# Token sums of the first group over the last two expert pairs, in the memory that staged the weight units

**Profile.** How to read it: one execution, slowest core, us unless ns; L and a number is a source line. 1 busy time by engine, 2 the same in 40 slices (tenths; PEclk the granted TensorE clock), 3 DMA queues, 4 the chain that set the end, 5 groups by cost and what they waited for, 6 DMA issues and landing times.

```text
span 919.4 us, 15295 instructions
## 1 busy us (share of the span) xinstructions
PE 888.5 (97%) x5008; PEld 722.6 (79%) x5008; DVE 494.2 (54%) x1349; ACT 352.8 (38%) x823; POOL 138.0 (15%) x234
## 2 busy tenths in 40 slices
PE   8999999989999989999999969999999999999996
PEld 6787878764888878878888858888888888888875
DVE  7778787857544436634442673455625546245530
ACT  6777767744222214422221441223422224222221
POOL 4112222233132221022000100000200001100012
PEclk9999999999999999999999979999999999999999
DMA  4534444276614444745332325540424502155201
GB/s 149 179 113 134 157 134 157 92 243 242 210 46 149 149 151 160 269 148 180 129 119 103 91 92 182 198 160 5 156 103 161 218 22 92 46 197 203 81 35 60
DMA packets 38802, 126.79 MB, mean 138 GB/s; under 512 B 5504, under 2 KB 12464, under 8 KB 35120
## 3 DMA queue, kind: packets, MB, share of 16 engines
q1 hardware_dynamic: 22944, 76.60, 24.2%
q0 software_dynamic: 8992, 26.80, 8.5%
q10 hardware_dynamic: 6768, 22.29, 6.7%
HBM read 87.63 MB, written 38.04 MB: 137 GB/s over the span
## 4 chain that ended last, share of the span: by engine, by line
PE 51%; DVE 2%; ACT 1%; issue 0%; POOL 0%; DVEq 0%; ACTq 0%
PE bank L909 9%; PE bank L911 9%; PE bank L910 9%; PE bank L758 7%; PE bank L760 7%; PE bank L759 7%; PE bank L787 1%; PE bank L872 1%; DVE w_lo L1681 1%; DVE t_lo L1854 0%; PE bank L753 0%; ACT t_hi L1280 0%; DVE gT_lo L1925 0%; DVE t_raw L1846 0%; DVE t_raw L1848 0%
## 5 line engine op out<-in xcount | busy, mean ns | idle before, releaser
L1313 ACT ACTIVATE snap<-bank 128x512 f32<-128x512 f32 x81 | 48.4, 598 | 194.3 <-PE bank L911 194.3
L909 PE MATMUL bank<-t_hi,slot 128*128 128x512 f32 x216 | 84.5, 391 | 0.0
L910 PE MATMUL bank<-t_lo,slot 128*128 128x512 f32 x216 | 84.5, 391 | 0.0
L911 PE MATMUL bank<-t_hi,slot 128*128 128x512 f32 x216 | 84.5, 391 | 0.0
L758 PE MATMUL bank<-w_hi,hT_hi 128*128 128x512 f32 x192 | 77.4, 403 | 2.6 <-DVE w_lo L1681 2.6
L758 PE MATMUL bank<-w_hi,xT_hi 128*128 128x512 f32 x192 | 76.6, 399 | 3.2 <-DVE xT_lo L1707 3.2
L759 PE MATMUL bank<-w_lo,hT_hi 128*128 128x512 f32 x192 | 76.2, 397 | 0.0
L760 PE MATMUL bank<-w_hi,hT_lo 128*128 128x512 f32 x192 | 76.0, 396 | 0.0
L1436 DVE CUSTOM_DVE_ANT_0 masked<-bank,masks 128x264 f32<-128x264 f32 (+1 forms) x192 | 67.2, 404 | 15.8 <-PE bank L672 15.0
L760 PE MATMUL bank<-w_hi,xT_lo 128*128 128x512 f32 x192 | 75.0, 391 | 0.0
L759 PE MATMUL bank<-w_lo,xT_hi 128*128 128x512 f32 x192 | 74.8, 390 | 0.0
(11 more groups left out here) (256 smaller groups left out, 1803.7 us busy)
## 6 DMA issues: line engine op xcount, KB each, us to landing
slot<-w_units SPq DMA_DIRECT2D x19, 1792.0 KB, 7.4
w_units<-slot ACTq DMA_DIRECT2D x9, 1792.0 KB, 6.8
w_sb<-in_moe_w SPq DMA_DIRECT2D x5, 2048.0 KB, 10.2
xr<-x_sorted POOLq DMA_DIRECT2D x28, 256.0 KB, 3.1
y_dense<-y POOLq DMA_DIRECT2D x26, 256.0 KB, 4.7
v_in<-in_v_p SPq DMA_DIRECT2D x16, 384.0 KB, 3.0
yr<-y_dense SPq DMA_DIRECT2D x12, 512.0 KB, 4.5
kT<-in_k_t SPq DMA_DIRECT2D x15, 400.0 KB, 5.2
```

What stands on the lines that cost most here:

```text
L909: pe.matmul(bank[to][:, :], a_hi, t_hi_of[:, c, :], start=first and c == 0, stop=False, skip_group_check=True)
L910: pe.matmul(bank[to][:, :], a_hi, t_lo_of[:, c, :], start=False, stop=False, skip_group_check=True)
L911: mm = pe.matmul(bank[to][:, :], a_lo, t_hi_of[:, c, :], start=False, stop=c == 1, skip_group_check=True)
L1313: act.activation(snap[k][:, :], bank[2 + 3 * (s % 2)][:, :], ACT.Copy).then_inc(snap_kept, 1)
```

**Starting point.**

| what | value |
|---|---|
| median of 3 runs | 922.11 us (921.18 to 923.57) |
| the profiled execution, its own time | 921.43 us |
| its span in the profile | 919.4 us |
| TensorE busy | 888.5 us, 97% of the span |
| VectorE busy | 494.2 us, 54% |
| ScalarE busy | 352.8 us, 38% |
| mean granted TensorE clock | 0.991 |

**Computes.**

```python
for e in range(E):                       # 8 experts, D 512, F 1024
    mask = e_idx == e
    h = np.maximum(x[mask] @ w1[e], 0.0)
    out[mask] = gate_w[mask, None] * (h @ w2[e])
...
h = np.maximum(np.maximum(x @ w1, x @ w2), x @ w3)   # 512 -> 768
return (h @ w_out).astype(np.float32)                # 768 -> 512
```

**Change tried.** The staging buffers of the weight units become tiles of their own below the experts' raw weights, and `turned`, which holds the sums and blocks of the tokens, lies over them. Parts 0 and 1 of the first group are turned and summed in the pair before the last, parts 2 and 3 in the last, the third ahead of the first `down` product and the fourth between the two. All units are stored, each a pair later, and all three slots of the ring are loaded once the last pair's `up` products have been read. `P1` waits for the low parts of the blocks only. The loads of `x` rows are issued ahead of the stores of `y`.

```diff
-        slot = [sb(ctx, f"slot{i}", [P, 2, 7, 2, P], F32R) for i in range(2)]
         expert_raw = ExitStack()
+        stage = [sb(expert_raw, f"stage{i}", [P, 2, 7, 2, P], F32R) for i in range(2)]
...
-        t_hi = sb(three, "t_hi", [P, 4, 2, HN], F32R)
-        slot.append(sb(three, "slot2", [P, 2, 7, 2, P], F32R))
-        z_a = sb(three, "z_a", [P, HN])
+        turned = sb(three, "turned", [P, 2, 14, 2, 2 * P], F32R)
+        o_a = sb(three, "o_a", [P, 2, DM])
         gT_hi = sb(three, "gT_hi", [P, F3C, 2 * HN], F32R)
         snap = [sb(three, f"snap{i}", [P, HN]) for i in range(3)]
+        z_a = sb(three, "z_a", [P, HN])
+        slot = [sb(three, f"slot{i}", [P, 2, 7, 2, P], F32R) for i in range(3)]
         z_sum = [z_a, sb(three, "z_b", [P, HN])]
...
-            return s >= 2 if s < NU else s % NU >= 3
+            return s < NU or s % NU >= 3
...
+        def block_of(k):
+            return turned[:, :, k, :, :]
+        def blocks_at(k, n, q):
+            return turned[:, q // 2, k:k + n, :, (q % 2) * P:(q % 2 + 1) * P]
...
+            sp.wait_ge(ups_done, 1)
+            sp.wait_ge(ends_ready, 1)
+            loaded = sp.value_load(n_tiles[0:1, 3:4], min_val=32, max_val=16 * (TMAX // 2 + 1))
             stored = sp.value_load(n_tiles[0:1, 2:3], min_val=32, max_val=16 * TMAX)
-            sp.wait_ge(experts_done, 1)
+            sp.wait_ge(x_loaded[0], loaded)
             sp.wait_ge(w_stored, 16 * NU + 16)
...
+                if k == 1:
+                    pool.memset(stage[0][:, :, :, :, :].rearrange("p a b c n -> p (a b c n)").bitcast(F32), 0.0).then_inc(w_unit_made, 1)
...
+            def load_next(j):
+
+                pool.wait_ge(x_turned, j - 1)
+                load_x(row_of(j), j % 2)
+
+            store_y(0, 0, 0, True)
+            load_next(4)
+            store_y(1, 1, P)
+            for i in range(1, SURE - 1):
+                load_next(2 * i + 3)
                 if i == 1:
                     pool.wait_ge(marks_made, 1)
                     pool.wait_ge(pos_out_ready, 1)
                     pool.wait_ge(dense_ready, 1)
                 for t in range(3 * (i - 1), min(3 * i, NT)):
                     scatter_marks(t)
+                load_next(2 * i + 4)
                 store_pair(i)
...
-                def pair(i):
+                def pair(i, first=False, second=False):
+                    if second:
+                        pe.wait_ge(b_lo_made, 2)
                     up(i, 0)
                     up(i, 1)
                     turn_h(i, 0)
                     turn_h(i, 1)
                     turn_x(i + 1, 0)
+                    if first:
+                        pe.wait_ge(hT_lo_made, 4 * i + 2)
+                        turn_y(0, 0)
                     pe.wait_ge(y_kept, 2 * i + 1)
                     down(i, 0, 7)
+                    if first:
+                        pe.wait_ge(hT_lo_made, 4 * i + 4)
+                        turn_y(0, 1)
                     down(i, 1, 0)
...
                 def last(i):
+                    if i == SURE:
+                        pe.wait_ge(b_lo_made, 2)
                     up(i, 0)
                     up(i, 1)
                     turn_h(i, 0)
                     turn_h(i, 1)
-                    turn_y(0, 0)
-                    pe.wait_ge(hT_lo_made, 4 * i + 2)
-                    turn_y(0, 1)
+                    if i == SURE - 1:
+                        pe.wait_ge(hT_lo_made, 4 * i + 2)
+                        turn_y(0, 0)
+                        pe.wait_ge(hT_lo_made, 4 * i + 4)
+                        turn_y(0, 1)
+                    turn_y(0, 2)
                     pe.wait_ge(y_kept, 2 * i + 1)
                     down(i, 0, 7)
                     pe.wait_ge(hT_lo_made, 4 * i + 4)
-                    turn_y(0, 2)
                     turn_y(0, 3)
                     down(i, 1, 0)
...
-                        pe.matmul(bank[to][:, :], a_hi, t_hi_of[:, c, :], start=first and c == 0, stop=False, skip_group_check=True)
-                        pe.matmul(bank[to][:, :], a_hi, t_lo_of[:, c, :], start=False, stop=False, skip_group_check=True)
-                        mm = pe.matmul(bank[to][:, :], a_lo, t_hi_of[:, c, :], start=False, stop=c == 1, skip_group_check=True)
+                        pe.matmul(out_of, a_hi, block_of(hi)[:, :, c, :], start=first and c == 0, stop=False, skip_group_check=True)
+                        pe.matmul(out_of, a_hi, block_of(lo)[:, :, c, :], start=False, stop=False, skip_group_check=True)
+                        mm = pe.matmul(out_of, a_lo, block_of(hi)[:, :, c, :], start=False, stop=c == 1, skip_group_check=True)
...
-                    seven(s, "P1", bank_of(s, 0), A11, b_hi[:, B11, :, :], b_lo[:, B11, :, :], True)
+                    seven(s, "P1", bank_of(s, 0), A11, B_HI + B11, B_LO + B11, True)
...
+                    pe.wait_ge(b_lo_made, 4 * g + 4)
+                    p1(s_0)
                     pe.wait_ge(t_made, 4 * g + 4)
-                    if g == 0:
-                        pe.wait_ge(w_unit_made, NU + 1)
-                    p1(s_0)
                     p5(s_0)
...
+                def pair_until_turned(i, p=None, n=None):
+                    if n is None and i == SURE - 1:
+                        act.wait_ge(y_stored, 16 * FIRST_TILES)
+                        load_y(act, 0, 0)
                     flag_1 = first_of(2 * i + 1)
                     split_w1(2 * i + 1, flag_1, lambda: keep_xT(i, 1))
+                    if n is not None:
+                        store_unit(p, n - 1)
+                        load_raw(p, n)
+                    elif i == SURE - 1:
+                        store_unit(FP, -1)
...
+                    elif i == SURE - 1:
+                        act.wait_ge(w_unit_made, NU + 1)
+                        act.wait_ge(w_stored, 16 * NU + 16)
+                        for q in (0, 1):
+                            turned_hi(0, q)
+                            sums_hi(0, q)
+                        load_y(act, 0, 1)
...
                 def last(i):
                     flag_1 = pair_until_turned(i)
-                    for q in (0, 1):
-                        turned_hi(0, q)
-                        sums_hi(0, q)
+                    if i == SURE - 1:
+                        act.wait_ge(w_unit_made, NU + 1)
+                        act.wait_ge(w_stored, 16 * NU + 16)
+                        for q in (0, 1):
+                            turned_hi(0, q)
+                            sums_hi(0, q)
+                        load_y(act, 0, 1)
+                    turned_hi(0, 2)
                     split_w2(2 * i + 1, flag_1)
-                    for q in (2, 3):
-                        turned_hi(0, q)
-                        sums_hi(0, q)
+                    sums_hi(0, 2)
+                    turned_hi(0, 3)
+                    sums_hi(0, 3)
...
+                    elif i == SURE - 1:
+                        combine(0, 0)
                     keep_y(i, 0, 7)
+                    if n is None and i == SURE - 1:
+                        combine(0, 1)
                     keep_y(i, 1, 0)
...
+                def combine_lows(g, q):
+                    a, b = (bank[n][:, :].rearrange("p (c n) -> p c n", n=P) for n in turn_banks(g, q))
+                    b22 = b[:, 2:4, :]
+                    n = 4 * g + q
+                    dve.tensor_tensor(blocks_at(B_LO + B11, 2, q).rearrange("p a c n -> p (a c) n"), a,
+                                      blocks_at(B_HI + B11, 2, q).rearrange("p a c n -> p (a c) n").bitcast(F32), ALU.subtract)
+                    dve.tensor_tensor(blocks_at(B_LO + B22, 1, q).rearrange("p a c n -> p (a c) n"), b22,
+                                      blocks_at(B_HI + B22, 1, q).rearrange("p a c n -> p (a c) n").bitcast(F32), ALU.subtract
+                                      ).then_inc(b_lo_made, 1)
                     dve.wait_ge(t_hi_made, n + 1)
                     dve.wait_ge(t_sums_made, n + 1)
-                    dve.tensor_tensor(t_lo[:, :, :, at], t_raw[q % 2][:, :, :, :], t_hi[:, :, :, at].bitcast(F32), ALU.subtract
+                    dve.tensor_tensor(blocks_at(T_LO, 4, q), t_raw[q % 2][:, :, :, :], blocks_at(T_HI, 4, q).bitcast(F32), ALU.subtract
                                       ).then_inc(t_made, 1)
...
                 def last(i):
-                    flag_1 = pair_until_turned(i)
-                    combine(0, 0)
-                    combine(0, 1)
+                    flag_1 = pair_until_turned(i, True)
+                    if i == SURE - 1:
+                        combine(0, 0)
+                        combine(0, 1)
+                    combine_sums(0, 2)
                     split_w2(2 * i + 1, flag_1)
+                    combine_lows(0, 2)
                     keep_y(i, 0, 7)
-                    combine(0, 2)
                     combine(0, 3)
                     keep_y(i, 1, 0)
```

(111 more changed lines are left out.)

21 lines of the change are left out of this document (1 added, 20 removed).

**Effect.** Run time went down by 1.7%.

The changed kernel takes 906.46 us (median of 4 runs, 904.49 to 907.01), against 922.21 us before: the ratio is 0.9825, with a 95% interval of 0.9812 to 0.9838. It is faster by 15.75 us. The forecast was 913 us, 909 to 919.5; the direction was right and the gain nearly twice what was expected. The profiled execution took 904.49 us, with a span of 903.0 us.

A forecast was written before the change was run, and what follows sets the result against it. TensorE was taken to bound the kernel, at 97% of the span. About 12 us lost at the seam, minus 2 and minus 1, gave 9 us gained: 913 us, range 909 to 919.5 us.

The forecast's parts named there:

- the change can only win at the seam: Between the experts and the maxout layer, where TensorE stands still or runs slowly; together about 12 us.
- the x loads were hardly waited for, and I give them nothing: Loads of x rows: hardly any waiting on them, so no gain was counted.
- 12 us lost there before: Experts to maxout layer: TensorE idling of 2.55 and 5.24 us, plus some 1.5 and 2.5 us from lowered clock.
- some 2 us of idling and part of a clock dip left: Ahead of P1 after the change: about 2 us of TensorE idling stay, with part of a lowered clock.
- The first wait: TensorE's 2.55 us for the split of the last tile's w2, queued behind two token sums; forecast to go.
- The second: TensorE's 5.24 us for the fourth part's sums before P1; about 2 us of idling forecast to stay.
- about 8 us of VectorE's work against 6.4 of TensorE's: Behind the first down product: VectorE's remaining splits, copy and sums against transposes and second down product; about 2 us idling.
- The clock dip: Lower granted clock after the idling that stays before P1; part of it was expected to remain.
- the 1 us set aside: Final 1 us subtracted in the sum 12 minus 2 minus 1, beside the 2 us of idling.
- The early P1: P1 no longer waits for the last subtraction, which before ended just ahead of 545.96; no separate size given.
- The rival: At P1: three loads share bandwidth, first lands after some 22 us; with disturbed attention start 923 us; slower: chance 0.05.
- The clearing on GpSimd: New clearing might disturb the start of the attention; part of the 923 us case, not priced alone.

**Why the prediction was right in direction and too small in size.**

The measured outcome has two main causes, two about equal gains. About 8 us come from the seam between the experts and the maxout layer (from the last pair but one to the end, 424.4 us before and 416.2 after), and another 8 us from the expert pairs ahead of it: with only the unit stores moved and the x loads put ahead, and the seam left as it was, the kernel took 912.74 us against 920.72, and from pair 1 to pair 11 exactly as long as the changed kernel (244.74 and 244.73 us, against 252.70 before).

**The step that failed** was that the change can only win at the seam, together with "the x loads were hardly waited for, and I give them nothing". TensorE was 97% busy, but the missing share was not all at the seam. Ahead of it stood waits of 2.46, 0.42 and 0.30 us for the low part of an x tile and of 2.19 us for x rows, with a stretch of low clock behind the last: 8.0 us by the distance between the same transposes in the two traces. These waits stand in the trace of the kernel before; the forecast priced none of them.

**What removed them** was two parts of the change: the x order, to which the forecast gave nothing, and the moved unit stores, which it did not price. The unit store, 1792 KB, had been issued just ahead of the jump of ScalarE's loop, and ScalarE then issued nothing for 7.6 us, the store's own landing time being 7.3 us. With the store put just past ScalarE's jump, ScalarE went on at once, but VectorE, whose jump came while the same store was on the queues, stood for 7.28 us, 4.2 of them after its next input was there, and the kernel took 923.54 us. With the stores moved into the middle of the next pair, as in the change, TensorE no longer waited behind a jump. The x loads had stood behind a y store that waited 7.7 us for the one before it; put ahead, they were in time. Neither part was worth much alone: 918.75 us with the stores alone, where the wait for x rows grew to 2.75 us, and 919.43 us with the x order alone, where the waits behind the jumps stayed. The two together gained 8.0 us by the medians, where the gains of each alone add up to 3.3. From pair 1 to pair 11 the traces have 7.96 us less with both, and 2.69 (stores) and 3.55 (x order) less alone, so most of that difference lies elsewhere. The trace with the x order alone is of one of its shortest executions: those with a mean granted clock of 0.993 took 917.3 to 917.9 us, those with 0.989 took 920.8 to 922.2. Where that clock was lost stays open, and so does what made the wait of 0.30 us, which is not behind a jump.

The Trainium skill, in "Runtime: NRT & Kernel Launch", section "Instruction fetch mechanics", says that a taken branch to a target outside the pages held makes the engine fetch that page by DMA before it can go on. The traces agree in kind: three packets of the instruction queue fall into the 7.6 us, none into the six us behind a store that no jump follows, and the stand comes and goes with the transfer on the queues at the jump. The page gives no length for it.

**The seam itself was forecast well, in part by two misses that nearly cancel.** Forecast: 12 us lost there before, of which 9 would come back, with some 2 us of idling and part of a clock dip left. Measured: 8.2 us came back. The first wait went, since the split of w2 runs beside the first down product. The second shrank from 5.24 to 1.83 us; about 8 us of VectorE's work against 6.4 of TensorE's was the estimate. The clock dip did not come: the granted clock is 1.00 across the seam, which gave back the 1 us set aside. What the forecast did not have is a new wait of 1.38 us at the head of the last pair, where ScalarE issues the load of y rows just ahead of a branch and then does nothing for 5.81 us; with that load issued past the branch the wait was gone and the kernel took 903.99 us, 2.5 us less, with intervals that overlap.

**The early P1** was counted as a small piece of the seam. With P1 waiting again for all sums the kernel took 907.50 us, 1.0 us more than the changed kernel; the wait before P1 was 3.3 us and the clock behind it fell to a mean of 0.72 over five microseconds. How the rest of the seam's 8 us divides between the two parts moved a pair ahead and the earlier split of w2, no run took apart.

**The rival** on the other side, three unit loads sharing bandwidth so that P1 waits for its unit, did not come about: P1, at 531.91 us, waited for the sums of the fourth part; the three units landed one behind the other, 7.1, 11.0 and 15.7 us after their issues, the first at about 524 us. The clearing on GpSimd did not disturb the attention either: the transposes of pair 1 came at 242.30 and 242.10 us.

**What to carry to other kernels.**

When a change touches several places, price each of them from the waits of the whole span, small ones too; a few microseconds of waiting in a loop can add up to as much as the visible gap. Look at what an engine issues just before its loop or branch jumps, and what the other engines have on the queues when they jump: issue the large transfer where no engine is about to jump. A load that others wait for belongs ahead of a store that waits for its predecessor to land, and where two such delays stand in one loop, try the edits together as well as alone: here neither gained more than 2.0 us by itself, and both gained 8.0.

**What the runs showed of the hardware.**

An engine that jumped while a large transfer was on the queues did nothing for 7.6 us (ScalarE, behind 1792 KB), 7.28 us (VectorE, behind the same and 512 KB more) and 5.81 us (ScalarE, behind 1024 KB at a branch). Not all of that is lost time. With the store past the jump, ScalarE made the next xT_hi 3.7 us sooner (331.98 instead of 335.70); of the 7.28 us, 4.2 lie past the moment when VectorE's next input was ready; and in place of the 5.81 us ScalarE still had 3.94 without work, waiting for TensorE, with the load past the branch. ScalarE needed 0.51 us between the same two issues when the store came past the jump. That the wait is the fetch of instructions behind the data is argued from the packets of the instruction queue and from the three edits that moved it; no run measured the fetch by itself. In the first of the three the instruction packets came more than 4.5 us into the stand, when the store's data ran out; why they did not come sooner stays open. The Trainium skill, in "DMA: Bandwidth & Descriptors", section "Queues, rings and completion order", says that a DMA engine takes turns between its queues and drains a whole packet, typically some 9 to 17 descriptors, before it switches. By an estimate from that figure, if each of the store's 128 pieces of 14 KB is one descriptor, an engine's share of eight (of 16 engines) is less than one such packet, and a fetch behind it waits for all of it. The 7.6 us of ScalarE would agree with that, but no run here shows how the pieces are packed.

Idle stretches of 2.55 us and 3.3 us of TensorE were followed by a lower granted clock (means of 0.73 and 0.72 over five microseconds), and one of 1.83 us was not (1.00). The length of the stretch alone does not settle it: in the kernel before, the clock behind the wait of 2.46 us stayed at 1.00 and behind the wait of 2.19 us it fell (a mean of 0.77 from 395 to 400 us).
